# One quarter of a weight's low part computed on VectorE and no longer on GpSimd

## The diff under test

Chunk 1 of the low part of the first weights is computed by VectorE, after the softmax of unit 6 and before the low part of the tokens' chunk 1. It has its own semaphore. GpSimd's pieces are now chunk 0, and chunks 2 and 3; TensorE waits for VectorE's semaphore at chunk 1, and the load of the third weights waits for both engines.

```diff
         def w_done(slot):
             k = W_ORDER[0].index(slot)
-            return (w_lo_pool, 3) if k == 0 else (w_lo_dve, k)
+            return (w_lo_pool, 2) if k == 0 else (w_lo_dve, k)
...
             def load_weights(k):
+                if k == 2:
+                    sp.wait_ge(w_lo_second, 1)
                 if k >= 2:
                     sp.wait_ge(*w_done(W_ORDER[0][k - 2]))
...
             def first_lo_w(part):
                 pool.wait_ge(w_hi, 1)
-                c, slot = (slice(0, 1), slice(1, 2), slice(2, KC))[part], W_ORDER[0][0]
+                c, slot = (slice(0, 1), slice(2, KC))[part], W_ORDER[0][0]
                 nc.gpsimd.tensor_tensor(W[:, slot, 1, c, :], w_raw[:, 0, c, :], W[:, slot, 0, c, :].bitcast(F32),
                                         ALU.subtract).then_inc(w_lo_pool, 1)
...
             first_lo_w(0)
             pool_values(V_BY_POOL[1])
             last_values(V_BY_POOL[1])
+            pool_values(FIRST - 2)
             first_lo_w(1)
-            pool_values(FIRST - 2)
-            first_lo_w(2)
             pool_values(FIRST - 1)
...
+            def second_lo_w():
+                slot = W_ORDER[0][0]
+                dve.wait_ge(w_hi, 1)
+                nc.vector.tensor_tensor(W[:, slot, 1, 1:2, :], w_raw[:, 0, 1:2, :], W[:, slot, 0, 1:2, :].bitcast(F32),
+                                        ALU.subtract).then_inc(w_lo_second, 1)
+
             for i in range(-1, FIRST - 1):
                 turn(i)
+            second_lo_w()
             fill_lo_piece(0, 1)
             turn(FIRST - 1)
...
                 for c in chunks:
-                    if a == 0 and c < 3:
-                        pe.wait_ge(w_lo_pool, 1 + c)
+                    if a == 0 and c == 1:
+                        pe.wait_ge(w_lo_second, 1)
+                    elif a == 0 and c < 3:
+                        pe.wait_ge(w_lo_pool, 1 + c // 2)
```

More of the change, by code:

```diff
@@ L292, in build @@
         w_hi, w_lo_pool, w_lo_dve = sem("w_hi"), sem("w_lo_pool"), sem("w_lo_dve")
+        w_lo_second = sem("w_lo_second")
         fill_hi, fill_lo = sem("fill_hi"), sem("fill_lo")
```

## The program it belongs to

```python
k_p = k.reshape(B, H, Sp, 8, D).mean(axis=3)
v_p = v.reshape(B, H, Sp, 8, D).mean(axis=3)
scores = np.matmul(q, k_p.transpose(0, 1, 3, 2)) / np.sqrt(D)
attn = softmax(scores)                       # over the 72 pooled keys
x = np.matmul(attn, v_p)                     # -> (2304 tokens, 512)
h = x @ w_in                                 # 512 x 2048
g = np.where(h >= 1, h, np.where(h <= -1, 0, (h + 1) ** 2 / 4))
x = g @ w_out                                # 2048 x 512
h2 = x @ w2_in
out = (np.maximum(h2, 0) + np.log1p(np.exp(-np.abs(h2)))) @ w2_out
```

## Where the time went without the edit

| | before |
|---|---|
| median of three runs | 812.37 us |
| lowest of three runs | 811.83 us |
| the profiled execution's own time | 812.15 us |
| its span in the trace | 810.3 us |
| TensorE (PE) busy | 802.3 us, 99% |
| VectorE (DVE) busy | 506.4 us, 62% |
| ScalarE (ACT) busy | 409.5 us, 51% |
| GpSimd (POOL) busy | 326.6 us, 40% |
| mean granted TensorE clock | 1.0 of full speed |

### One profiled run, no edit

The page is one execution under the profiler, slowest core; times in us unless marked ns, Lnnn a source line. Parts: engine busy times, 40 slices in busy tenths (PEclk is TensorE's granted clock), DMA queues, the critical chain, the costliest instruction groups (busy, mean ns, idle before and its releaser), DMA issues.

```text
span 810.3 us, 12744 instructions
## 1 busy us (share of the span) xinstructions
PE 802.3 (99%) x4942; PEld 779.8 (96%) x4942; DVE 506.4 (62%) x593; ACT 409.5 (51%) x671; POOL 326.6 (40%) x318
## 2 busy tenths in 40 slices
PE   9999999999999999999999999999999999999998
PEld 8679999899999999999999999999999999999998
DVE  4967675652233497768798883333333889778763
ACT  5876555555345444435364665444445643544432
POOL 6877786765546430000010277677765500000000
PEclk9999999999999999999999999999999999999999
DMA  8937776774554797465560036656658998845854
GB/s 192 210 105 216 222 235 184 211 237 156 174 206 156 265 389 281 158 244 196 181 232 3 0 137 231 217 202 206 231 206 294 379 408 254 255 164 201 230 127 79
DMA packets 137276, 167.62 MB, mean 207 GB/s; under 512 B 66048, under 2 KB 125824, under 8 KB 132608
## 3 DMA queue, kind: packets, MB, share of 16 engines
q1 hardware_dynamic: 99400, 157.95, 57.7%
q10 hardware_dynamic: 37816, 8.85, 5.2%
HBM read 96.01 MB, written 70.78 MB: 206 GB/s over the span
## 4 chain that ended last, share of the span: by engine, by line
PE 92%; POOL 2%; ACT 1%; SPq 1%; DMA 1%; DVE 1%; issue 0%; DVEq 0%; POOLq 0%
PE ps L1806 42%; PE ps L1730 24%; PE ps L1746 22%; PE ps L1677 1%; PE ps L1633 1%; PE ps L1830 1%; SPq L558 1%; PE ps L1657 1%; DMA v_raw<-in_v_dram 1%; POOL v_raw L726 1%; SPq L553 0%; DVE xs L1332 0%; ACT qT L870 0%; POOL v_raw L729 0%; POOL ops L796 0%
## 5 line engine op out<-in xcount | busy, mean ns | idle before, releaser
L1806 PE MATMUL ps<-xs,Tm 128*128 128x384 f32 x1968 | 341.9, 334 | 0.1
L1806 PEld LDWEIGHTS ps<-xs,Tm 128*128 128x128 f32 x1968 | 341.1, 188 | 0.4 <-issue 0.4
L1730 PE MATMUL ps<-xs,W 128*128 128x384 f32 x1152 | 208.2, 337 | 0.7 <-DVE xs L1332 0.4
L1730 PEld LDWEIGHTS ps<-xs,W 128*128 128x128 f32 x1152 | 198.8, 188 | 6.3 <-issue 5.1
L985 ACT ACTIVATE xs<-ops 128x768 fp32r<-128x768 f32 (+1 forms) x149 | 112.5, 825 | 155.5 <-PE ps L1806 146.8
L1332 DVE TENSOR_TENSOR xs<-ops,xs 128x768 fp32r<-128x768 f32 (+1 forms) x149 | 131.8, 946 | 1.4 <-ACT xs L985 1.4
L794 POOL TENSOR_TENSOR ops<-ops 128x384 f32<-128x384 f32 x48 | 62.0, 1293 | 133.5 <-DVE ops L1376 78.3
L1746 PE MATMUL ps<-Xo_t,Wo 128*128 128x384 f32 x576 | 108.4, 335 | 0.8 <-DVE u L1397 0.7
L1376 DVE SCALAR_TENSOR_TENSOR ops<-ps,t_a 128x768 f32<-128x768 f32 x48 | 45.9, 957 | 92.7 <-ACT t_a L1003 91.9
L1746 PEld LDWEIGHTS ps<-Xo_t,Wo 128*128 128x128 f32 x576 | 100.4, 188 | 1.7 <-DVE u L1397 1.0
L1001 ACT ACTIVATE t_a<-ps 128x768 f32<-128x768 f32 x48 | 39.0, 813 | 100.1 <-PE ps L1730 100.1
(11 more groups left out here) (106 smaller groups left out, 730.6 us busy)
## 6 DMA issues: line engine op xcount, KB each, us to landing
gops<-ops SPq DMA_DIRECT2D x48, 1344.0 KB, 5.8
ops<-gops SPq DMA_DIRECT2D x36, 1536.0 KB, 6.6
w_raw<-in_moe_w_in_dram SPq DMA_DIRECT2D x16, 512.0 KB, 7.1
t_raw<-in_moe_w_out_dram SPq DMA_DIRECT2D x6, 1024.0 KB, 10.9
X<-gops SPq DMA_DIRECT2D x11, 384.0 KB, 6.6
out_dram<-y_out ACTq DMA_DIRECT2D x88, 48.0 KB, 2.5
k_raw<-in_k_dram SPq DMA_DIRECT2D x8, 288.0 KB
q_raw<-in_q_dram SPq DMA_DIRECT2D x16, 144.0 KB, 6.3
```

Of the source, the lines that this page charges most:

```text
L1730: last = mm(banks[:, tb, :], W[:, slot, part, c, f * P:(f + 1) * P], x[:, x_part, at:at + TB], start=c == 0 and s == 0, stop=c == KC - 1 a ...
L1806: last = mm(banks[:, d, :], t[:, part, j, d * P:(d + 1) * P], g[:, g_part, at * TB:(at + 1) * TB], start=at == 0 and s == 0, stop=at == JJ ...
```

## Forecast, written ahead of the run

A relay of GpSimd, VectorE and TensorE was taken to set the end of the stretch before the input product's matmuls run freely. Of 0.7 us gained, contention left about 0.2, giving 812.1 us, between 811.2 and 813.2.

## Measured

About level: a run takes 0.36% more time than it did.

| | before | after |
|---|---|---|
| median of 12 runs each, taken side by side | 812.5 us | 815.33 us |
| ratio to the kernel before, 95% interval | 1 | 1.0036 [1.0025, 1.0047] |
| profiled execution's own time, its span | 812.15, 810.3 us | 814.8, 813.0 us |
| executions with a mean granted clock of 1.0 | 27 of 27 | 4 of 22 |

The kernel is 0.36% slower, about 2.9 us. Some executions of most kernels here, the one before included, took 824.6 to 827.6 us at a mean clock of 0.979; they, and the one trace of the change that fell among them, are left out of every ratio and comparison. The counts in the last row hold the later series too; for the kernel before they hold only those.

What follows compares the result with a forecast made beforehand.

Steps and rivals of the forecast that it cites:

- delays the halving of unit 6: Before the first layer's input product: removing GpSimd's 0.73 us piece starts the halving, and otherwise serves TensorE, about 0.7 us earlier.
- the two engines hinder each other: Where GpSimd's halving meets VectorE's subtraction: the halving takes 1.99 us against 1.26, the subtraction 1.74 against 1.01.
- The first step that failed: Ahead of chunk 1: the halving meets the added piece at 42.95, ends about 44.1; chunk 1's low piece ends 45.0 to 45.7.
- The second step that failed: After the relay, TensorE is busy almost without a gap: about 0.2 us won stays, and nothing more.
- The sentence on the slower side: VectorE loses both meetings, chunk 1 and all behind it come a microsecond late: 813.4 us; chance of slower 0.01.

## Afterwards

### Why the prediction was wrong

The forecast was 812.1 us, a gain of a few tenths. The kernel became 0.36% slower (815.33 against 812.5 us).

Some names first. The first layer's input product runs in chunks 0 to 3; TensorE starts chunk 1 when VectorE has made the low part of the tokens' chunk 1, by a subtraction; the operation added to VectorE, the weights' chunk 1, now stands ahead of it. GpSimd pools the values of a unit by sums of pairs in two operations, called the halving, and in the changed kernel its piece of the weights' chunks 2 and 3 stands right behind them.

The main cause is a chain of two links. First, the operation added to VectorE makes its next subtraction, the low part of the tokens' chunk 1, ask for the memory when GpSimd is already at work; it then lets two GpSimd operations go first (0.79 and 1.26 us) and takes 2.70 us in place of 1.01, and TensorE idles 1.64 to 1.88 us for it. With nothing altered in the changed kernel but a wait that holds GpSimd's second operation back until that subtraction is done, the kernel took 811.82 us, 0.999 of the time before. Second, behind that idle stretch the granted TensorE clock usually falls to half, for 6.8 us in the trace of the change that shows it. With the idle stretch filled by matmuls that nobody reads, the subtraction still took 2.71 us, but all ten executions kept a mean clock of 1.0, where the change beside it kept it in two of ten. From the first to the last instruction the filled kernel took 811.5 us, the change 814.05 and the kernel before 810.2 (medians).

The sum, from the trace of the change whose chunk 0 starts where it did before: chunk 1 starts 5.17 us after chunk 0 in place of 3.50, +1.67 us. Behind it two waits that TensorE had before (0.68 us for the sum of the pooled values, 0.42 us for the low part of the tokens' chunk 2) are gone, so that the change at full clock, in its other trace, needs 8.23 us from chunk 1 to chunk 3 in place of 9.60, -1.37 us. At the lower clock it needs 11.32 us, +3.09 us. Together +3.39 us (16.49 against 13.10), with 756.1 us behind it in both. So the late subtraction by itself costs 0.3 us in this sum, and 0.76 us in the one trace that has the full clock throughout (13.86 against 13.10); the clock costs the rest. All executions compared agree with it: the four of the change at a mean clock of 1.0 took 813.2 us in the mean, the five at 0.998 took 814.5 and the thirteen at 0.994 or 0.996 took 816.0, where the kernel before took 812.4.

Point by point:

- That GpSimd's piece of the weights' chunk 1 (0.73 us) delays the halving of unit 6, and that VectorE and TensorE idle for it, was right. With GpSimd's side of the change alone (nobody computing the piece, the matmuls reading the high part in its place) the kernel took 811.32 us, a ratio of 0.9988 [0.9974, 1.0001], and chunk 3 started 11.70 us after chunk 0 in place of 13.10; the prediction had put this gain at 0.7 us.
- That the two engines hinder each other was right. The Trainium skill (SBUF — State Buffer, "Who interferes with whom") says that a VectorE instruction with two SBUF inputs contends with a GpSimd instruction that reads SBUF, and that issue order decides which of them blocks. The trace agrees on the contention, with 2.70 us for a subtraction that takes 0.95 us when it is alone. On the order it does not: by the starts on record the subtraction stood ready at 43.58 and the weight piece only at 44.21, and the weight piece went first.
- The first step that failed: the prediction let the halving yield to the added operation and end at about 44.1, and had the low part of the tokens' chunk 1 end between 45.0 and 45.7. That let the subtraction wait for one more GpSimd operation at most. But the halving had begun first and did not yield: its first operation kept its 1.28 us, and in all five traces where the added operation met it, that operation ended 0.28 to 0.30 us behind it, with a duration of 0.56 to 1.46 us. So the subtraction found GpSimd's next operation already begun. In the trace nearest to the forecast's times it waited for that second half of the halving and for the weight piece right behind it, and ended at 46.28. With the weight piece held back it ended at 45.43, inside the range forecast. Nor does it need GpSimd's new order: with the old order kept and the operation merely added on VectorE, the subtraction again took 2.70 us and TensorE idled 2.54 us.
- The second step that failed, and the larger one, is a term put at nothing: "After that TensorE is busy almost without a gap, so what is won stays, and nothing more". Only durations were added up, as if an idle stretch cost its own length; the lower clock behind it cost 3.09 us. The sentence on the slower side had the right mechanism, a microsecond's delay of chunk 1, and no price for the clock: it ended at 813.4 us. The change's four executions at full clock took 812.47, 812.65, 812.98 and 814.80 us, so without the clock the forecast would have been near, though still on the side of a gain.
- The first trace of the change would have misled: it has the full clock and starts chunk 0 at 43.00 in place of 41.12. That late start is seen as well, at 43.27, in the kernel with GpSimd's side alone, whose four other executions took 810.84 to 811.41 us; it does not need the added operation. What makes it is not shown.

What stays open: why the clock held in 4 of the 22 executions of the change, and why VectorE's waiting subtraction is passed over between two particular GpSimd operations but not behind the second. How much the change would gain with both links removed was not tried beyond the one wait, whose 0.999 [0.9976, 1.0004] is no proven gain.

### What to carry to other kernels

Moving work between VectorE and GpSimd moves the moments at which they ask for the same memory; follow the next operations of both engines past the moved one, and count every operation that stands ready on the other engine, not only the first. In a kernel whose TensorE is busy nearly all the time, price an idle stretch of TensorE by what the clock does behind it: here 1.67 us of delay, of which 1.37 us were regained, cost 3 us more through the clock. Look at the mean clock of many executions before reading one trace, since the one trace can be the exception.

### What the runs showed of the hardware

- TensorE's granted clock fell to 0.50 (1.2 GHz) after idle stretches of 1.64 us (the change) and 2.54 us (the operation merely added on VectorE) amid dense work, and came back after some 6.8 us of work at the lower level; after 1.88 us in another execution of the change it did not fall. The Trainium skill (TensorE: Matmul & The Clock Gate, "What's actually happening") has a clock at these two levels, set by how busy TensorE was of late; the traces agree on the levels, 0.50 and 1.00.
- VectorE's subtraction waited through two GpSimd operations in a row (0.79 and 1.26 us), although by its start on record it stood ready 0.13 us after the first began; at the next joint VectorE went first and GpSimd's halving took 1.99 us. Wherever it let GpSimd go first, it ended 0.81 to 0.83 us behind the last operation that went ahead of it.
- The start of the first matmuls on the weights (chunk 0) scattered from 40.40 to 43.27 us between the traces compared, of kernels that are alike up to that point, and two executions of the same program, the change, differ by 1.74 us in it (41.26 and 43.00).
